# Two loads of down-projection weights moved ahead of stores, and the first mean moved behind the last row tile's transposes

**Trace summary.** How to read it: one execution, slowest core, us unless ns; L and a number is a source line. 1 busy time by engine, 2 the same in 40 slices (tenths; PEclk the granted TensorE clock), 3 DMA queues, 4 the chain that set the end, 5 groups by cost and what they waited for, 6 DMA issues and landing times.

```text
span 993.9 us, 16369 instructions
## 1 busy us (share of the span) xinstructions
PE 984.2 (99%) x5797; PEld 891.5 (90%) x5797; DVE 642.9 (65%) x1267; ACT 455.4 (46%) x974; POOL 336.9 (34%) x310
## 2 busy tenths in 40 slices
PE   9999999999999999999999999999999999999998
PEld 5777677799999999999999999989989899898996
DVE  5777779687657887789683687714847148371441
ACT  5777687635344335345242343523615236152341
POOL 3877766411401643335335244120221202212022
PEclk9999999999999999999999999999999999999999
DMA  7576655277735856667479478243463434634212
GB/s 225 169 226 194 176 163 158 96 261 268 276 148 196 318 196 234 222 243 286 180 268 338 163 295 298 81 172 135 180 240 109 171 127 180 246 112 171 118 34 94
DMA packets 73905, 192.97 MB, mean 194 GB/s; under 512 B 8481, under 2 KB 38433, under 8 KB 67681
## 3 DMA queue, kind: packets, MB, share of 16 engines
q1 hardware_dynamic: 73824, 191.93, 54.0%
HBM read 150.42 MB, written 41.49 MB: 193 GB/s over the span
## 4 chain that ended last, share of the span: by engine, by line
PE 92%; DVE 4%; ACT 1%; issue 1%; DMA 1%; SPq 0%; POOL 0%; DVEq 0%; ACTq 0%
PE banks L1786 18%; PE banks L1788 18%; PE banks L1787 18%; PE banks L1919 7%; PE banks L1918 7%; PE banks L1917 7%; PE banks L1687 5%; PE banks L1721 5%; PE banks L1649 4%; PE banks L1697 1%; DVE wu L1334 1%; DMA stage_d<-w 1%; DVE scratch L1498 1%; PE banks L1662 1%; PE banks L1664 0%
## 5 line engine op out<-in xcount | busy, mean ns | idle before, releaser
L1786 PE MATMUL banks<-xb,wu 128*128 128x384 f32 x864 | 289.0, 334 | 0.0
L1788 PE MATMUL banks<-xb,wu 128*128 128x384 f32 x864 | 288.7, 334 | 0.0
L1787 PE MATMUL banks<-xb,wu 128*128 128x384 f32 x864 | 288.6, 334 | 0.0
L817 POOL TENSOR_TENSOR wd<-stage_d,wd 128x512 fp32r<-128x512 f32 x84 | 117.2, 1401 | 472.4 <-ACT wd L1005 472.4
L1786 PEld LDWEIGHTS banks<-xb,wu 128*128 128x128 f32 x864 | 162.2, 188 | 0.4 <-issue 0.2
L1787 PEld LDWEIGHTS banks<-xb,wu 128*128 128x128 f32 x864 | 162.2, 188 | 0.2
L1788 PEld LDWEIGHTS banks<-xb,wu 128*128 128x128 f32 x864 | 162.2, 188 | 0.0
L1077 ACT ACTIVATE scratch<-scratch 128x384 f32<-128x384 f32 x144 | 75.3, 523 | 113.0 <-DVE scratch L1456 51.1
L1086 ACT ACTIVATE hid_main<-scratch 128x384 fp32r<-128x384 f32 x144 | 72.2, 517 | 117.8 <-DVE scratch L1498 117.8
L1505 DVE TENSOR_TENSOR hid_main<-scratch,hid_main 128x384 fp32r<-128x384 f32 x144 | 88.3, 627 | 40.6 <-ACT hid_main L1086 36.3
L1005 ACT ACTIVATE wd<-stage_d 128x512 fp32r<-128x512 f32 x84 | 51.6, 630 | 136.9 <-PE banks L1919 100.2
(11 more groups left out here) (185 smaller groups left out, 1708.2 us busy)
## 6 DMA issues: line engine op xcount, KB each, us to landing
wu<-kept SPq DMA_DIRECT2D x48, 1792.0 KB, 9.9
stage_d<-w SPq DMA_DIRECT2D x84, 256.0 KB, 2.8
kept<-ws SPq DMA_DIRECT2D x14, 1024.0 KB, 5.2
kept<-wu SPq DMA_DIRECT2D x12, 768.0 KB, 4.4
qk_raw<-qk_t SPq DMA_DIRECT2D x15, 576.0 KB, 3.4
cum_b<-cum_dram SPq DMA_DIRECT2D x30, 256.0 KB, 4.3
kept<-xb SPq DMA_DIRECT2D x6, 1024.0 KB, 5.2
kept<-ws SPq DMA_DIRECT2D x8, 768.0 KB, 5.4
```

Source lines behind the costliest of these rows:

```text
L817: nc.gpsimd.tensor_tensor(wd[:, d % 2, 1, :], stage_d[:, d % 2, :], f32(wd[:, d % 2, 0, :]), ALU.subtract).then_inc(wd_split, 1)
L1786: nc.tensor.matmul(dst, w_hi_part, m_hi, start=start, stop=False)
L1787: nc.tensor.matmul(dst, w_hi_part, m_lo, start=False, stop=False)
L1788: return nc.tensor.matmul(dst, w_lo_part, m_hi, start=False, stop=stop)
```

**Old kernel.**

| what | before |
|---|---|
| median of three runs | 995.56 us |
| the profiled execution's own time | 995.69 us |
| its span in the trace | 993.9 us |
| TensorE matmul busy | 984.2 us (99%) |
| VectorE busy | 642.9 us (65%) |
| ScalarE busy | 455.4 us (46%) |
| GpSimd busy | 336.9 us (34%) |
| chain that ended last: TensorE | 92% |
| mean DMA rate over the span | 194 GB/s |

**Computes.**

```python
# attention: 4 batches, 8 heads, 576 positions, 64 per head
decay = cum[:, :, :, None] - cum[:, :, None, :]          # cum: running sum of log(f)
scores = np.where(causal, -1e9, q @ k.T / 8 + decay)
x = softmax(scores) @ v                                  # -> x [2304, 512]
# first layer, 512 -> 1536 -> 512
xn = x / np.sqrt(np.mean(x * x, axis=-1, keepdims=True) + 1e-6) * rms_g
g = xn @ w_gate
x = (silu(g) * (xn @ w_val)) @ w_out
# second layer, 512 -> 2048 -> 512
out = silu(x @ w_in) @ w_out2
```

**Change tried.** In the first group the load of down-projection piece 4 is issued before the last cycle's remaining stores and loads instead of after them, and the load of piece 5 before the stores of two raw units instead of between them and the next. In attention, TensorE makes the mean squares of pairs 9 and 10 after the transposes of the last row tile instead of before them.

```diff
@@ SyncE, the queue
                     if PLAIN <= n + 1 < NCYC and n != CYCLES_OF[g][0]:
                         load_up(n + 1)
+                    if g == 0 and n == final:
+                        load_down(g, 4)
                     for q in sums[1:]:
                         keep_and_load(q)
                     job(("cycle", n))
                 if g == 0:
-                    load_down(g, 4)
+                    load_down(g, 5)
                     for q in RAW_IN_DOWN:
                         keep_raw(q)
-                    load_down(g, 5)
                     keep_and_load(SUMS_IN_DOWN[0])
                     keep_and_load(SUMS_IN_DOWN[1])
@@ TensorE, attention
                 scores(p, 2)
-                if p in MEAN_PAIRS:
-                    first_mean(MEAN_PAIRS.index(p))
                 if p > 0:
                     transposes(p - 1, TAIL, "t0", range(NFULL))
                     transposes(p - 1, TAIL, "t1", range(NFULL, NT))
+                if p in MEAN_PAIRS:
+                    first_mean(MEAN_PAIRS.index(p))
                 scores(p, 3)
                 both(p, 0)
                 if p in MEAN_PAIRS:
                     pe.wait_ge(mean_out, MEAN_PAIRS.index(p) + 1)
```

**Effect.** The kernel needs nearly the same time, 0.2% less.

Against the kernel before, measured beside it on the same chips, the changed kernel takes 0.998 of the time, with a 95% interval of 0.9971 to 0.9989. That is 2.0 us less, within 1.1 to 2.9 us; the two medians over all runs lie 1.25 us apart. Its median over 22 runs is 992.91 us (989.52 to 994.47); the kernel before has 994.16 us over 22 runs (991.76 to 996.49), so the 995.56 us of its first three runs lay high. The profiled execution took 989.52 us.

A forecast was written before the change was run, and what follows sets the result against it. TensorE, busy for 99% of the span, was taken as the bound, so only its pauses could be regained: 1.3 (mean) + 0.6 (piece 4) + 0.7 (piece 5) = 2.6 us, from 995.56 to 992.9 us, range 990.8 to 995.6 us.

The forecast's parts named there:

- The mean: Attention, pairs 9 and 10: transposes placed before the mean cover TensorE's wait for x; 0.65 us a pair, 1.3 us in all.
- Piece 4: First down-projection: early load shortens TensorE's pause from 1.35 to 0.75 us, GpSimd's squares holding the rest; 0.6 us gained.
- Piece 5: First down-projection: TensorE's pause shrinks from 1.00 us, ScalarE held by sums until 260.33 us; 0.7 us gained.
- the loads' term: First down-projection: gain from both early loads, 0.6 us before piece 4 plus 0.7 us before piece 5.
- The strongest way to the other side: Queue waits for piece 2's low part; late weights stop TensorE some 4 us, 997.5 us; slower by over 0.5%: 0.03.

**Why the prediction was right.**

The prediction was 992.9 us with a gain of 2.6 us. The measured median was 992.91 us, and the gain 2.0 us (1.1 to 2.9 us) by the ratio, 2.30 us in the two traces.

The main cause of the gain is that TensorE is busy for 99% of the span and the change took away 2.30 us of its few pauses: 1.43 us in the two pairs of heads that hold the mean, and 0.87 us before the down-projection's pieces 4 and 5. Nothing behind gave it back: from attention's pair 3 to the end the time fell from 947.18 to 944.88 us, by just these 2.30 us. In a second profile of the kernel before that stretch was 947.09 us. The mean's share repeats: in nine profiles with the mean in its new place, a pair that holds it takes 11.20 to 11.23 us. The loads' share is less sure: in a third profile with the loads in their old places the two pauses were 1.93 us instead of 2.35 us together, which would leave 0.45 us of the 0.87 us. By measured times alone, the mean's place was 0.1 us (1.4 us faster to 1.2 us slower) and the two loads 1.0 us (2.1 us faster to 0.2 us slower), which separates neither from nothing; the split is shown by the traces.

**The mean.** It was put at 0.65 us a pair, on the reading that TensorE waited for VectorE's write of x and that the transposes would cover it. It was 0.71 us a pair: 0.55 us of waiting for x, and 0.17 us that the value products had stood for VectorE to read the mean, a wait that the forecast didn't count by itself. The reading was tested from both sides. With the mean put further forward than before, the wait for x grew from 0.55 to 1.27 us and the pair from 11.92 to 12.78 us. With the mean put one step later than the change does, the pair took 11.67 us instead of 11.2 us, now because the value products waited 0.43 us for VectorE to read the mean.

**Piece 4.** The pause was forecast to shrink to 0.75 us, as GpSimd would be held by the squares; it shrank to 0.90 us. The mechanism was right, since with the squares moved behind the low parts the pause was gone. The pause was forecast 0.15 us too short because GpSimd's low part was taken at 1.27 us and took 1.45 us: it began at 251.34 us, while a step of VectorE ran until 251.66 us. The squares themselves were stretched in the same way, which the forecast took as given: the addition took 2.71 us beside VectorE and 1.85 us a moment later without a two-input step beside it.

**Piece 5.** The pause was forecast at 0.3 us and was 0.58 us. The forecast had ScalarE held by the high part of a unit's sums, which it makes first. That was right: with ScalarE's high part of piece 5 put ahead of those sums the pause was gone. What was mis-sized is again GpSimd's low part, 1.80 us instead of 1.27 us. It began at 255.69 us, while VectorE's low part of the sums ran until 256.34 us. With VectorE held back it took 1.28 us and the pause was gone too. So the pause needs both, the order on ScalarE and the longer low part. These two misses make the loads' term 0.87 us instead of 1.3 us, and with the mean's 1.43 us the sum is 2.30 us instead of 2.6 us.

**One thing that the prediction passed over.** It gave a share to each load. By one profile each, they have none of their own. With the load of piece 5 alone put back, the pauses were 0.90 and 1.76 us, 2.66 us together against 2.35 us before the change. With the load of piece 4 alone put back there was one pause of 2.27 us, and behind it TensorE's clock fell to half, which cost 1.63 us more.

**The absolute time came out closer than the reasoning deserves.** It was worked out from 995.56 us, the median of three runs; the kernel before has 994.16 us over 22 runs. The start of a launch alone moves the time by up to 4.1 us: over the profiles, the value products of attention's pair 3 began anywhere from 42.8 to 47.0 us. The two profiles that one would first compare differ by 6.2 us, and 3.9 us of that is this start. A reader who put all 6.2 us down to the change would have been wrong by a factor of almost three. The kernel before, profiled again, had the early start without any change.

The strongest way to the other side, that the queue's new wait would make later units late, was not seen: from pair 3 to the end the time fell by just what the two pairs and the two pauses lost, 2.30 us, and by 0.90 us with the loads moved alone. A late landing of weights does stop TensorE in four of fourteen profiles, for 0.3 to 0.7 us near 577 us, but one of the four has the loads in their old places, and the changed kernel's profile has no such wait.

**What to carry to other kernels.**

When a change is worth less than the spread between launches, compare the profiles from a common instruction behind the uneven start, and add up the pauses; the sum should close, as it did here at 2.30 us, and where it doesn't, another wait has to be found before the edit is judged. When several transfers wait in one queue, look at which piece is released last: here bringing piece 4 forward alone only handed its pause to piece 5. And when a load is moved, look at what else the piece needs: here another order on GpSimd took away the 1.48 us of pauses that the early loads had left.

**What the runs showed of the hardware.**

TensorE's speed in the first 20 us differs from launch to launch of one program. In the profile of the kernel before, a group of matmuls at 5.61 us took 3.75 us, in that of the changed one 2.04 us. The granted clock in the page's rows doesn't show all of it: windows of the kernel before have 1.00 from 4 to 20 us, though its matmuls there took 0.41 us where they later take 0.28 us. In windows of the changed kernel it is 0.65 from 8 to 12 us. The Trainium skill, "TensorE: Matmul & The Clock Gate", section "What's actually happening", says that the number of slow matmuls at a kernel's start varies between runs of the same kernel; the traces agree. The same page warns under "Seeing it yourself" that the recorded clock events can be unreliable on this chip; the 1.00 beside matmuls of 0.41 us instead of 0.28 us agrees.

Doubling the warm-up to 18 matmuls (6.55 us instead of 4.02 us) took most of that spread away: six runs lay within 0.95 us, twelve of the kernel without it within 4.1 us. The median fell by 2.4 us (991.19 to 988.80 us), although the warm-up itself is 2.5 us longer.

A two-operand instruction of VectorE of 128x256 took 0.42 us alone and 1.38 to 2.06 us beside one of GpSimd, and GpSimd's of 128x512 took 1.28 us with VectorE kept off and 1.80 us beside it. The one that starts second ends a steady time after the first: a VectorE step of 0.42 us ended 0.27 to 0.29 us after GpSimd's low part that began at 251.34 us in the changed kernel, at 257.24 us in the kernel before and at 250.60 us in the one with the squares behind, and GpSimd's low parts begun at 251.34 and 255.69 us ended 1.13 and 1.15 us after VectorE's instruction. So the second does most of its work only when the first is done.

In the kernel with the load of piece 4 put back, TensorE stood for 2.27 us, ran some 1.3 us at the full rate and then about 3 us at a granted clock of 0.50. Behind pauses of 1.35 to 1.76 us at the same place, in four other profiles, no such dip is seen.
